# Assembling 32-token inverses: 64x64 zero-padded products in place of 32x32 ones

**Trace summary.** One profiled execution on the slowest core, in us unless ns is written; L12 is line 12 of the kernel. 1 busy time (PEld: TensorE's weight loads), 2 busy tenths in 40 slices (PEclk: granted clock), 3 DMA queues, 4 the chain that ended last, 5 costly groups with the idle time before them and its releaser, 6 DMA issues. The chain is left out here.

```text
span 825.0 us, 26222 instructions
## 1 busy us (share of the span) xinstructions
PE 633.2 (77%) x11754; PEld 559.9 (68%) x11755; DVE 196.6 (24%) x403; ACT 187.1 (23%) x486; POOL 190.1 (23%) x493
## 2 busy tenths in 40 slices
PE   3458867677797866779105899999999999999864
PEld 2347756666686766653105899999999999995422
DVE  3224333343334232222403100110000110006103
ACT  5434333333333211123602001000000000004102
POOL 3364344543344521010470000000000000002730
PEclk9998677786756675579556999999999999999978
DMA  6787666557555353057246404224040330404986
GB/s 143 124 129 117 104 101 113 101 105 116 81 95 106 62 81 61 5 176 285 76 154 233 153 0 153 74 79 153 0 153 20 132 142 11 153 0 154 371 279 230
DMA packets 237184, 99.46 MB, mean 121 GB/s; under 512 B 206368, under 2 KB 229280, under 8 KB 237088
## 3 DMA queue, kind: packets, MB, share of 16 engines
q1 hardware_dynamic: 209824, 88.15, 40.5%
q10 hardware_dynamic: 24960, 4.72, 3.4%
q0 software_dynamic: 2304, 5.13, 1.7%
HBM read 77.65 MB, written 20.33 MB: 119 GB/s over the span
## 5 line engine op out<-in xcount | busy, mean ns | idle before, releaser
L830 PE MATMUL ebank<-xsT,wb 128*128 x768 | 144.9, 348 | 4.0 <-issue 3.9
L830 PEld LDWEIGHTS ebank<-xsT,wb 128*128 128x128 f32 x768 | 141.5, 191 | 5.4 <-issue 5.2
L838 PE MATMUL ebank<-hT,wb 128*128 128x216 f32 x768 | 142.8, 346 | 0.0
L838 PEld LDWEIGHTS ebank<-hT,wb 128*128 128x128 f32 x768 | 140.3, 190 | 0.0
L876 DVE TENSOR_SCALAR hT<-ebank 128x432 f32<-128x432 f32 x48 | 29.2, 607 | 249.1 <-PE ebank L830 249.1
L1183 POOL MEMSET own<- 128x8 f32 x1 | 0.1, 105 | 311.5 <-POOLq L753 311.5
L853 ACT COPY yT<-ebank 128x432 f32 x16 | 8.3, 520 | 233.6 <-PE ebank L838 233.6
L420 POOL TENSOR_TENSOR inv<-inv,tmp 128x15 f32<-128x15 f32 (+4 forms) x180 | 50.1, 278 | 14.1
L419 POOL TENSOR_TENSOR tmp<-blk,inv 128x15 f32<-128x15 f32 (+4 forms) x180 | 47.7, 265 | 13.3
L272 ACT ACTIVATE MB<-mask,bet 128x64 f32<-128x64 f32 x192 | 48.3, 336 | 0.0
L817 PE MATMUL ebank<-ident,x_rows 128*128 128x128 f32 x72 | 11.2, 331 | 45.2 <-DMA x_rows<-sorted_rows 45.2
(11 more groups left out here) (208 smaller groups left out, 795.7 us busy)
## 6 DMA issues: line engine op xcount, KB each, us to landing
wb<-in_moe_w SPq DMA_DIRECT2D x26, 1536.0 KB, 10.2
lt_rows<-LP SPq DMA_DIRECT2D x48, 128.0 KB, 4.0
TK<-inverse_rows SPq DMA_DIRECT2D x12, 512.0 KB, 4.3
x_rows<-in_moe_w SPq DMA_DIRECT2D x4, 1536.0 KB, 12.4
x_rows<-sorted_rows SPq DMA_DIRECT2D x4, 1155.0 KB, 10.3
k_sb<-in_k SPq DMA_DIRECT2D x48, 96.0 KB, 3.9
q_sb<-in_q SPq DMA_DIRECT2D x48, 96.0 KB, 3.4
v_sb<-in_v ACTq DMA_DIRECT2D x24, 192.0 KB, 4.3
```

The costliest lines, as they stand in the source:

```text
L830: mm = pe.matmul(bank[b][:, at:at + WIN], wb1[:, half, i, f * P:(f + 1) * P], xsT[:, i, bass.ds(col, WIN)], start=(i == 0), stop=(i == KT ...
L838: mm = pe.matmul(bank[HB + d // PER][:, d % PER * WIN:(d % PER + 1) * WIN], wb2[:, half, f, d * P:(d + 1) * P], hT[:, f, :], start=(f == 0 ...
```

**Old kernel.**

| | before |
|---|---|
| median of the timed runs | 828.13 us |
| profiled execution | 826.68 us, span 825.0 us |
| mean granted TensorE clock | 0.838 |
| PE busy / instructions | 633.2 us (77%) / 11754 |
| PE weight loads busy / instructions | 559.9 us (68%) / 11755 |
| DVE (VectorE) busy | 196.6 us (24%) |
| ACT (ScalarE) busy | 187.1 us (23%) |
| POOL (GpSimd) busy | 190.1 us (23%) |

**Computes.**

```python
batch, n_heads, seq, head_dim = (4, 8, 768, 48)
k_n = k / (np.linalg.norm(k, axis=-1, keepdims=True) + 1e-06)
state = np.zeros((B, H, D, D), dtype=np.float32)
for t in range(S):
    kt, vt, bt = (k_n[:, :, t], v[:, :, t], beta[:, :, t, None])
    y[:, :, t] = np.einsum('bhd,bhde->bhe', q[:, :, t], state)
    v_old = np.einsum('bhde,bhd->bhe', state, kt)
    state = state + bt[:, :, :, None] * np.einsum('bhd,bhe->bhde', kt, vt - v_old)
# then: x = _moe_ref(attention output, ...); return _moe2_ref(x, ...)
```

**Change tried.** A set's first inverse products (E) and second ones (T) each go from 32 products of 32x32 tiles to 16 of 64x64. For E to come out in place, the two 16-token inverses of a 32-block are no longer both at columns 0 to 15 of TK's group 0: the first inverse of the other 32-block of the chunk goes to columns 16 to 31, and the rest stays zero. EB becomes block diagonal, 64 columns a head instead of 32; the eviction to it, one fused multiply and add over 128 columns, becomes a multiply and then an add over 256 columns, since the masks now differ by column. ET's results move 128 columns up. The store of the inverses becomes four DMAs instead of two, with 3,072 runs of 64 bytes instead of 4,096. GpSimd's setup gets four more memsets, and its masks are wider.

```diff
-        EB = sb("EB", [P, H, C2])
+        EB = sb("EB", [P, H, 2, C2])
...
-                                for j in range(2):
-                                    mm = pe.matmul(ET[quarter(r, j), 0, h * 16:(h + 1) * 16], LP[quarter(r, j), b % RING, 0, h, C2 * j:C2 * j + C2],
-                                                   TK[quarter(r, j), b // 2 % 2, b % 2, h, 0, 0:16], start=True, stop=True)
+                                mm = pe.matmul(ET[half(r), 0, h * C2:(h + 1) * C2], LP[half(r), b % RING, 0, h],
+                                               TK[half(r), b // 2 % 2, b % 2, h, 0], start=True, stop=True)
...
-                                for j in range(2):
-                                    mm = pe.matmul(ET[quarter(r ^ g, j), g, P + p * C2:P + (p + 1) * C2], EB[quarter(r, j), h],
-                                                   TK[quarter(r, j), b // 2 % 2, b % 2, h, 1], start=True, stop=True)
+                                mm = pe.matmul(ET[half(r ^ g), g, TC + p * C2:TC + (p + 1) * C2], EB[half(r), h].rearrange("p b n -> p (b n)"),
+                                               TK[half(r), b // 2 % 2, b % 2, h, 1], start=True, stop=True)
...
-                    dve.scalar_tensor_tensor(EB[:, :, 0:16], ET[:, 0, 0:16 * H].rearrange("p (h n) -> p h n", h=H), lower[:, 0:1],
-                                             bc(unit32[:, 0:16].unsqueeze(1), [P, H, 16]), ALU.mult, ALU.add).then_inc(ev_e, 1)
+                    dve.tensor_tensor(left, ET[:, 0, 0:TC].rearrange("p (h b n) -> p h b n", h=H, b=2), bc(lower[:, :, :].unsqueeze(1), [P, H, 2, 16]),
+                                      ALU.mult).then_inc(ev_l, 1)
+                    dve.wait_ge(ev_l, b + 1)
+                    dve.tensor_tensor(left, left, bc(units[:, :, 0:16].unsqueeze(1), [P, H, 2, 16]), ALU.add).then_inc(ev_e, 1)
...
                 for j in range(2):
-                    sp.dma_start(tinv_dram[m % 2, j::2, :, :, 16 * j:16 * j + 16].rearrange("p r k c -> p (r k) c"),
-                                 inv[j::2, :, :, :].rearrange("p r k c -> p (r k) c")).then_inc(inv_out, 16)
+                    to = slice(16 * j, 16 * j + 16)
+                    sp.dma_start(tinv_dram[m % 2, 2 * j::4, :, 0, to], inv[2 * j::4, :, 0, :]).then_inc(inv_out, 16)
+                    sp.dma_start(tinv_dram[m % 2, j::2, :, 1, to], inv[j::2, :, 1, :]).then_inc(inv_out, 16)
```

**Outcome.** The edit saved 3.8% of the run time.

The changed kernel takes 797.07 us in the median of five runs (793.03 to 801.77), the kernel before 828.62 us (827.51 to 831.69) beside it: ratio 0.9617, 95% interval 0.9586 to 0.9649.

A forecast was written before the change was run, and what follows sets the result against it. The prediction took the arrival of instructions to bound TensorE in the attention; -14 us from gaps, +7 from VectorE and +2 from the first products made -5 us, so 823 us, 809 to 837 in 8 of 10 cases.

The forecast's parts named there:

- the arrival of instructions: Attention stage: instructions come in 82 transfers, one for about 287 of TensorE's 23,509; taken as the bound there.
- the size of the gain from the gaps: Attention: TensorE's instruction gaps of 2.3 us a slot shrink by 0.6 us, 14 us off over 24 slots.
- The cost on VectorE: EB eviction: two dependent steps, 0.9 us with semaphore, 0.55 us more a slot; half exposed, 7 us.
- The cost of the larger products: First inverse products on 64x64 tiles: about 0.2 us more, half hidden, 2 us; second ones left as they are.
- The strongest way to end slower: Attention slots: gaps shrink only 9 us, longer VectorE chain and slower first products exposed, 18 us, giving 837 us.

**Why the prediction was wrong.**

**The main cause, and what the prediction had of it.** TensorE's instructions in the attention arrive in blocks of 256, one per 4.2 us on average (52 transfers from 100 to 320 us). Small products on 32x32 tiles ran through one block in 1.7 us, and TensorE then stood for 2.39 us. The change takes 128 of 784 instructions a slot (the work from one set of heads to the next) away, and the stage shrinks by 34 us (300 to 266) with TensorE busy 221.67 and 219.94 us. This is shown by putting the count back: with both sets of products on 32x32 tiles again the kernel took 824.96 us, with the 64x64 products kept and 32 useless products added 827.2 us, against 797.07 changed and 828.53 before; the first two have the same count of instructions and differ by 31.7 us in TensorE's busy time within the stage. With the second set alone put back, half of the instructions, it took 806.12 us. The prediction named the arrival of instructions as the bound, and that was right; it counted one transfer for about 287 instructions and did not see that the gaps stand 256 apart, nor the time that each block costs.

**The step that failed: the size of the gain from the gaps.** The prediction let the gaps (39.0 us from 100 to 320 us, 2.3 us a slot) shrink by the share of instructions removed, 16 to 29%, for 14 us in 24 slots. Measured, the issue waits of the stage fell from 62.1 to 18.3 us, by 43.8 us or 71%; against it stand 13.0 us more of waits for a named engine or DMA. Where supply is the limit, its price is a time per block of 256, so the count's share belongs to the whole slot of 12.48 us and not to its idle part. That would give 16% or 2.04 us a slot, 49 us over 24 slots, as the upper bound of an estimate; 1.46 us a slot came. A second error pushes the same way: by this reading a gap is what is left of the block's 4.2 us when it has run, and the new products run longer for each instruction. One set of first products had taken 0.76 us in 62 records before; after, 32 records took 1.12 or 1.27 us. Such a longer run fills what had been gap. Also, the sum took 39.0 us of gaps, three rows, where all issue waits of the same 220 us came to 52.0.

**The cost on VectorE.** Forecast: 0.55 us more a slot, half of it exposed, 7 us in all. The two steps measured 424 and 479 ns in the mean, 0.90 us together, as estimated. The Trainium skill's page VectorE: DVE Perf Modes, section The TRN2 errata — SBUF-src ops pay a fixed extra latency per instruction, gives (N + 151)/0.96 ns for a float32 add of two tensors, from which an estimate for 256 columns is 424 ns. The trace agrees: the adds have a median of 425 ns, with one of 1,679 ns that lifts their mean to 479, and the multiplies before them 424 ns. But little of the chain was exposed. TensorE's waits for EB did grow, from 0.6 to 10.3 us; yet with the add left out they went back to 0.6 while the stage, from the first set's second products to the last set's, shortened only from 253.4 to 252.2 us. The issue waits grew by 7.4 us and those for the DMA of the inverses by 2.3. So the add cost about 1 us; the rest of the lengthening, 76 ns a slot in the first step, wasn't tried alone. A reading that fits is that the next block of instructions is on its way while TensorE waits for EB.

**The cost of the larger products.** Forecast 0.2 us more a slot for the first set, 2 us in all; over the stage their busy time rose from 22.0 to 31.9 us, 0.41 us a slot. The second set, left out of the sum, fell from 22.9 to 20.5 us. What this cost in the end wasn't separated; at 784 instructions a slot, 31.7 us of busy time more moved the whole by 2.2 us.

**The strongest way to end slower** took the gaps to shrink by 9 us, with the VectorE chain and the first products exposed in full, 18 us. Neither half came true: the gaps shrank by 43.8 us, and leaving out the added VectorE step won about 1 us.

**What stays open.** Put back to 32x32 products, the kernel is still 0.5% quicker than before (interval 0.2 to 0.7%), some 4 us; whether the new store or another part of the change brings it wasn't separated. Nor was it measured what share of the gain the higher granted clock gives (0.75 in the stage after, 0.70 before), or why a slot lost 1.46 us and not 2.04.

**What to carry to other kernels.**

When a stage of many tiny matmuls shows idle time without a named releaser, count the instructions between the gaps. If they come every 256, price a change by instructions per slot first (here 12.48 us for 784, 11.02 us for 656) and by busy time last: fewer, larger, even zero-padded products won here although TensorE works longer for each. An extra step on another engine that TensorE waits for may cost little there: here the wait of 10.3 us in the trace was worth about 1 us. A wait in the list is worth only what is left once the next cause of idle time is counted. And an experiment that changes values upstream of a data-dependent stage has to be read by its own stage.

**What the runs showed of the hardware.**

- A block of 128 matmuls and 128 weight loads that ran for 1.7 us was followed by 2.39 us of standing, the next, which ran for 4.55 us, by 0.22 us. TensorE also stands so (2.28 and 1.35 us) where the DMA share is 0.08. Slots of 784 instructions took 12.27 to 12.48 us, of 720 11.68 us and of 656 11.02 us, which is 4.0 to 4.3 us for each 256.
- A transfer of the instruction queue starts 2.2 to 3.0 us ahead of the restart in all 30 gaps of over 1 us in the stage of the kernel before. One of them, in the 0.2 us from 197.6 us (columns: packets, MB, share):

```profile
q8 instruction: 1, 0.02, 27.5%
```

It takes 0.9 us of one DMA engine (27.5% of 16 engines' 0.2 us), and TensorE restarted only at 199.98 us. What fills the rest of the 2.2 us wasn't tried.

- The granted clock doesn't order the kernels. It was 0.70 in the stage before and 0.75 after, but 0.76 with the second set of products back on 32x32 tiles, whose slot is longer than the changed kernel's (11.68 against 11.02 us). At 784 instructions a slot, 0.70 and 0.72 go with 12.48 and 12.46 us. Whether the step from 0.70 to 0.75 gives a part of the gain isn't shown.
